# All three divisions of a softmax round moved to VectorE, behind the 32nd best

**Trace summary.** How to read it: one execution, slowest core, us unless ns; L and a number is a source line. 1 busy time by engine, 2 the same in 40 slices (tenths; PEclk the granted TensorE clock), 3 DMA queues, 4 the chain that set the end, 5 groups by cost and what they waited for, 6 DMA issues and landing times.

```text
span 957.1 us, 18470 instructions
## 1 busy us (share of the span) xinstructions
PE 902.5 (94%) x5132; PEld 691.4 (72%) x5133; DVE 673.5 (70%) x2379; ACT 642.3 (67%) x1462; POOL 656.1 (69%) x639
## 2 busy tenths in 40 slices
PE   5598999999999999999999999999999999999997
PEld 2254857668595776858677685957785998998996
DVE  6898899889898898978988888987612621251211
ACT  3698889789887889879897898877723322242221
POOL 7999998978987899878889789874562312222221
PEclk9999999999999999999999999999999999999999
DMA  7621212221121222122122212201043061106110
GB/s 245 211 58 46 59 43 70 96 71 52 58 59 42 69 59 69 44 61 65 43 61 56 64 49 68 59 26 35 26 138 110 13 222 65 44 33 231 54 55 33
DMA packets 69275, 70.88 MB, mean 74 GB/s; under 512 B 15456, under 2 KB 50560, under 8 KB 69184
## 3 DMA queue, kind: packets, MB, share of 16 engines
q1 hardware_dynamic: 65264, 59.44, 20.4%
q0 software_dynamic: 3920, 10.40, 3.4%
HBM read 59.05 MB, written 10.76 MB: 73 GB/s over the span
## 4 chain that ended last, share of the span: by engine, by line
PE 76%; ACT 11%; POOL 6%; issue 4%; DMA 1%; SPq 0%; DVE 0%; POOLq 0%; ACTq 0%
PE m_ps L1492 19%; PE m_ps L1574 11%; PE m_ps L1518 9%; PE s_ps L1557 7%; PE t_ps L1449 6%; PE m_ps L1506 6%; PE o_ps L1465 5%; PE s_ps L1432 3%; ACT probs L1004 3%; PE o_ps L1557 3%; POOL scores L846 2%; ACT probsT L1038 2%; PE s_ps L1426 2%; ACT below L986 1%; PE t_ps L1426 1%
## 5 line engine op out<-in xcount | busy, mean ns | idle before, releaser
L846 POOL TENSOR_TENSOR scores<-scores,below 128x576 f32<-128x576 f32 x144 | 182.9, 1290 | 88.7 <-ACT below L986 88.6
L1213 DVE MAX8 top<-upper 128x8 f32<-128x288 f32 x572 | 227.2, 447 | 0.3 <-issue 0.3
L1492 PE MATMUL m_ps<-xT,w_sb 128*128 128x192 f32 x1152 | 203.0, 329 | 3.5 <-ACT xT L1045 2.9
L1492 PEld LDWEIGHTS m_ps<-xT,w_sb 128*128 128x128 f32 x1152 | 185.3, 190 | 10.1 <-ACT xT L1045 6.4
L1215 DVE MATCH_REPLACE8 upper<-top,upper 128x288 f32<-128x288 f32 x429 | 185.8, 444 | 0.2 <-issue 0.2
L1038 ACT COPY probsT<-t_ps 128x384 f32<-128x384 f32 x240 | 107.6, 501 | 34.6 <-PE t_ps L1449 34.6
L1449 PEld LDWEIGHTS t_ps<-ident,probs 128*128 128x128 f32 x720 | 85.7, 141 | 49.3 <-ACT probsT L1038 23.6
L1449 PE MATMUL t_ps<-ident,probs 128*128 128x128 f32 x720 | 104.3, 276 | 15.8 <-ACT probsT L1038 15.1
L994 ACT ACTIVATE probs<-scores,shift 128x576 f32<-128x576 f32 x144 | 112.1, 787 | 10.4 <-issue 6.3
L1213 DVE MAX8 top<-lower 128x8 f32<-128x288 f32 x286 | 111.0, 445 | 0.0
L986 ACT ACTIVATE below<-scores,steep_kth 128x576 bf16<-128x576 f32 x144 | 109.3, 777 | 2.2
(11 more groups left out here) (214 smaller groups left out, 1703.6 us busy)
## 6 DMA issues: line engine op xcount, KB each, us to landing
k_sb<-keys_t SPq DMA_DIRECT2D x48, 288.0 KB, 2.6
v_sb<-values SPq DMA_DIRECT2D x48, 256.0 KB, 2.7
raw<-e_w SPq DMA_DIRECT2D x12, 1024.0 KB, 5.2
maxout_rows<-x_rows SPq DMA_DIRECT2D x18, 256.0 KB, 2.2
q_sb<-queries_t SPq DMA_DIRECT2D x48, 64.0 KB, 2.5
w_sb<-w SPq DMA_DIRECT2D x2, 1536.0 KB, 8.6
q_rest<-queries_t SPq DMA_DIRECT2D x96, 16.0 KB, 2.3
v_sb<-values SPq DMA_DIRECT2D x48, 32.0 KB, 2.7
```

What stands on the lines that cost most here:

```text
L846: nc.gpsimd.tensor_tensor(scores[:, r % RING, i, :], scores[:, r % RING, i, :], below[:, i, :], ALU.subtract).then_inc(masked_ready, 1)
L1213: nc.vector.max(best, src).then_inc(topk_step, 1)
L1492: ins = nc.tensor.matmul(dst[:, a * BLK:(a + 1) * BLK], w_sb[:, w, c, (first + a) * P:(first + a + 1) * P], xT[:, m % 2, c, b % SPAN * BLK ...
```

**Starting point.**

- time, median of 3 (lowest to highest): 958.43 us (957.02 to 960.77)
- profiled execution: time, span: 958.72 us, 957.1 us
- busy: PE, VectorE (DVE): 902.5 us (94%), 673.5 us (70%)
- busy: ScalarE (ACT), GpSimd (POOL): 642.3 us (67%), 656.1 us (69%)
- granted TensorE clock, mean: 0.995
- `kth` (L1261), 48 rows, first and last start: 23.1 us, 679.8 us
- VectorE MAX8 over 576 elements; over 288 (mean of one): 762 ns; 447 ns
- GpSimd division (L854), 50 rows, median: 753 ns
- GpSimd fold over 288 (L792, two forms), mean; subtraction over 576 (L846), mean: 1118 ns; 1290 ns
- chain that ended last, by engine: PE 76%, ACT 11%, POOL 6%, issue 4%

**Reference program.**

```python
def _attn_ref(q, k, v):                  # B, H, S, D = 4, 8, 576, 64
    scores = 1.0 / np.sqrt(D) * np.matmul(q, k.transpose(0, 1, 3, 2))
    kth = np.partition(scores, -32, axis=-1)[..., -32:-31]
    scores = np.where(scores >= kth, scores, -1000000000.0)
    attn = np.exp(scores - np.max(scores, axis=-1, keepdims=True))
    attn = attn / (np.sum(attn, axis=-1, keepdims=True) + 1e-09)
    return np.matmul(attn, v)

def reference(...):
    x = the heads of _attn_ref side by side, 2304 x 512
    x = np.maximum(np.maximum(x @ w1, x @ w2), x @ w3) @ w_out      # 512 -> 768 -> 512
    return the top expert of 8 (512 -> 1024 -> 512, relu) for each row, times its gate
```

**Patch.** VectorE makes sum and inverse of round r-1 behind `kth` of round r in every round, and then divides all three tiles itself. ScalarE divides nothing, GpSimd only the three tiles of the last round. PE's wait follows.

```diff
+GPSIMD_TILES = 0
-NEXT_ROUND = {"under2": 2, "exp0": 2, "exp1": 4, "exp2": 4, "divide1": 8, "divide2": 8}
+NEXT_ROUND = {"under2": 2, "exp0": 2, "exp1": 4, "exp2": 4}
@@ GpSimd
             def divide(r):
                 pool.wait_ge(inverses_ready, r + 1)
-                for i in range(GROUP if r == ROUNDS - 1 else 1):
+                for i in range(GROUP if r == ROUNDS - 1 else GPSIMD_TILES):
...
-                if in_range(r - 1):
+                if r == ROUNDS:
                     divide(r - 1)
@@ ScalarE
-                def divide(i):
-                    if r == ROUNDS - 1:
-                        return
-                    if i == 1:
-                        act.wait_ge(inverses_ready, r + 1)
-                    part = probs[:, r % PROB_BUFS, i, 0:SEQ]
-                    nc.scalar.mul(part, part, inverse[:, slot, i:i + 1]).then_inc(probs_divided, 1)
@@ VectorE
+            def divide(r):
+                dve.wait_ge(inverses_ready, r + 1)
+                for i in range(GPSIMD_TILES, GROUP):
+                    part = probs[:, r % PROB_BUFS, i, 0:SEQ]
+                    nc.vector.tensor_scalar(part, part, inverse[:, r % 2, i:i + 1], None, ALU.mult)\
+                      .then_inc(probs_divided, 1)
...
-                        if k == INVERSE_AT + 1 and i == 0 and r > LATE_SUMS:
-                            inverses(r - 1)
...
-                    if k == INVERSE_AT and r > LATE_SUMS:
-                        full_sums(r - 1)
...
                 nc.vector.tensor_reduce(kth[:, r % TOP_BUFS, :], smaller[:, :, :], AX.X, ALU.max).then_inc(kth_ready, 1)
-                if 1 <= r <= LATE_SUMS:
+                if r >= 1:
                     full_sums(r - 1)
                     inverses(r - 1)
+                    divide(r - 1)
@@ PE
                 if c == 0:
-                    pe.wait_ge(probs_ready, r + 1 if r < ROUNDS - 1 else ROUNDS + GROUP - 1)
-                    wait_apart(pe, passed, probs_divided, min(r + 1, ROUNDS - 1) * (GROUP - 1))
+                    early_rounds = min(r + 1, ROUNDS - 1)
+                    divided = early_rounds * GPSIMD_TILES + (GROUP if r == ROUNDS - 1 else 0)
+                    if divided > 0:
+                        wait_apart(pe, passed, probs_ready, divided)
+                    pe.wait_ge(probs_divided, early_rounds * (GROUP - GPSIMD_TILES))
```

More of the change, by code:

```diff
@@ L59 @@
 FOLD_OPS = 3
+GPSIMD_TILES = 0
 KEYS_OF_BATCH = PPB
 THIS_ROUND = {"scalars": 8, "under0": 8, "under1": 9}
-NEXT_ROUND = {"under2": 2, "exp0": 2, "exp1": 4, "exp2": 4, "divide1": 8, "divide2": 8}
+NEXT_ROUND = {"under2": 2, "exp0": 2, "exp1": 4, "exp2": 4}
 RECTIFY_AT = 8
-STEPS = ("scalars", "under0", "under1", "under2", "exp0", "exp1", "exp2", "divide1", "divide2")
-INVERSE_AT = 5
-LATE_SUMS = 2
+STEPS = ("scalars", "under0", "under1", "under2", "exp0", "exp1", "exp2")
 DIFFERENCES = (1, 1, 0, 0, 1, 1, 2, 2)
@@ L996, in exp @@
                                          accum_out=sums[:, slot, i, 0:1]).then_inc(exps_done, 1)
-                def divide(i):
-                    if r == ROUNDS - 1:
-                        return
-                    if i == 1:
-                        act.wait_ge(inverses_ready, r + 1)
-                    part = probs[:, r % PROB_BUFS, i, 0:SEQ]
-                    nc.scalar.mul(part, part, inverse[:, slot, i:i + 1]).then_inc(probs_divided, 1)
-                return [scalars] + [lambda i=i, f=f: f(i) for f in (under, exp) for i in range(GROUP)] \
-                    + [lambda i=i: divide(i) for i in range(1, GROUP)]
+                return [scalars] + [lambda i=i, f=f: f(i) for f in (under, exp) for i in range(GROUP)]
             def copy_scores(r, i):
```

**Estimate beforehand.** VectorE, close behind PE, was to need 13.9 to 14.8 us a round; 47 rounds from 23.1 us end at 676 to 719 against 679.8, saving 4 to adding 39 us. Leaning low with an allowance: +10 us, 968, range 946 to 1006.

**Effect.** Change in run time: +3.3%.

The changed kernel takes 990.61 us (989.58 to 991.86, 4 runs) against 959.5 us before in the same comparison: ratio 1.0328, 95% interval 1.03 to 1.0356, so 31 us slower. The profiled execution took 991.86 us with a span of 990.3 us.

The account below looks back on a forecast made before the run.

Parts of the forecast that it names:

- the last term of the sum: Attention rounds: leaning to the lower half, some added for rounds where PE or GpSimd still holds VectorE up: +10 us, 968.
- a wait for a GpSimd row: Slow-side rival, one chance in five: divisions wait for GpSimd rows of 1.1 to 1.3 us; 47 us more, about 1010.
- VectorE's own cost: Attention rounds: three divisions cost 1.1 to 2.0 us, serial steps some 0.3 more; VectorE's round becomes 13.9 to 14.8 us.
- the lower bound: VectorE's attention rounds: three divisions at 1.1 us, a round of 13.9 us, rounds ending at 676 us, saving 4 us.
- The wait for exponentials: VectorE in attention, 51.9 us between 100 and 600 us, about 1.4 us a round: moves behind kth and nearly disappears.
- The gain from relieving ScalarE and GpSimd: Each round: 1.34 us of divisions off ScalarE, 0.75 us off GpSimd; ScalarE's may take stalls off PE's chain.

**Why the prediction was wrong.**

**Direction and range.** It forecast slower, 968 us in a range of 946 to 1006; the kernel took 990.6 us against 959.5. The direction and the range held, the size did not: 10 us forecast, 31 measured.

**The main cause.** VectorE's divisions, in the form that the change gave them, did not get done while a GpSimd instruction ran (not one of the 141 lies wholly inside one), and were held behind such instructions for 31.9 us in all. Their 141 rows are busy 96.8 us, where 47 rounds at the unhindered 1.38 us make 64.9. One of them, in the first round of divisions, stood for 14.8 us behind twelve GpSimd instructions run without a pause; twelve later rounds lost 0.5 to 2.0 us each. All 28 long divisions end 313 to 321 ns behind the end of a GpSimd row. VectorE sets the pace of attention now, so all of it reached the end: the last 32nd best starts 32.8 us later. Three changes bear this out. With GpSimd made to wait once, for the three divisions of the first round, held time fell to 20.5 us and the time to 981.7 us. With GpSimd made to wait for the divisions in nearly every round as well, ahead of its subtractions, held time fell to 11.1 us and the time to 971.8 us. With the divisions in a slower form that also writes the sum of the row (809 ns instead of 515) no row was held, the rounds were alike at 14.87 us, and the time was 1002.3 us.

**The step that failed** is the last term of the sum, the allowance for rounds in which another engine still holds VectorE up: "+10 us", which makes the whole step from 958 to 968 us. The measured term is 31.9 us. The prediction named a wait for a GpSimd row, as a rival with a chance of one in five, and priced it at 1 us in every round, 47 us; its own sum had no more for such holds than the 10 us. In fact it struck about one round in four, 17.7 us in all, and once very hard, 14.2 us. The length of one GpSimd row, 1.1 to 1.3 us, which gave the rival its price, was not the bound in that case: the hold lasted a whole queue of such rows. (The rival's "about 1010" is also loosely added: 47 us lead from 958 to 1005 or from 968 to 1015.)

**How the divisions were held.** 26 of the 28 long divisions end right behind the one GpSimd row that was running when they started, and GpSimd's rows beside a division stretch in turn, from 0.80 to 1.02 us or from 1.28 to 1.49 us. The first division was held otherwise: its row starts at 39.29 us, and eleven GpSimd instructions that started later, from 40.53 us on, still ran ahead of it. In the form of `tensor_scalar` that also writes the sum of its row (809 ns) no division was held.

**Where the rest held.** VectorE's own cost was forecast at 1.1 to 2.0 us a round for three divisions and 13.9 to 14.8 us for the round; unhindered it was 1.29 us (0.43 start to start) and 13.95 us, near the lower bound, as the prediction leaned. That bound of 1.1 us takes a division over 576 elements at the 0.37 us of a pass over 288; no run shows such a division, and the changed kernel showed 0.43 us in its place. The wait for exponentials, 51.9 us between 100 and 600 us before, is gone, as forecast. The division takes 515 ns and the form that also writes its sum 809, and the 294 ns between them are near the 315 ns that MAX8 takes for 288 elements more, half of the 576 (447 ns over 288, 762 over 576). The periods of the changed kernel without the held time add up to 657.7 us from first to last 32nd best, against 656.8 before. As an estimate from these, load alone would have ended about level (0.9 us later), and 0.9 and 31.9 make the 32.8 us measured. In the two kernels in which GpSimd waits, the last 32nd best moved forward by as much as the held time fell (11.8 us for 11.4, 21.2 for 20.8), which fits this.

**The gain from relieving ScalarE and GpSimd** was paid away. With no divisions on any engine, and sum and inverse behind the 32nd best, the last 32nd best starts at 663.7 us, 16 us earlier than before; what the relief alone is worth was not parted. With the three passes on VectorE it starts 49 us later than that: 31.9 us by their being held, and 17 us by that part of their length which does not fill waits.

**Open.** Why the first division was held through twelve GpSimd instructions in a row, while nearly all later ones got in behind the one that was running, was not tried. No kernel ran with the divisions of 515 ns and nothing held.

**What to carry to other kernels.**

Before an elementwise pass moves to VectorE beside a busy GpSimd, ask whether its form is one that a GpSimd row holds up, as 28 of the 141 divisions were here, and none of those that also write their sum; if so, give it a price beyond its own length, for the rounds in which it meets a GpSimd row, and take GpSimd's longest unbroken stretch there as the worst case (here 14.6 us, from 39.17 to 53.73). Here 34 of 47 rounds lost nothing, twelve lost 0.5 to 2.0 us, and one lost 14.2 us. Place the pass where GpSimd waits anyway, or make GpSimd wait for it there: such waits took 19 us off the end, and GpSimd's idle time ahead of its subtractions stayed as it was (138.6 us against 139.7). And read the maximum beside the median: a mean of 742 ns hid rows of 515 ns and one of 14,756 ns.

**What the runs showed of the hardware.**

- A division held back shows as one long busy row (14,756 ns) on VectorE and as "issue" in the chain (14.01 us); no wait names GpSimd.
- GpSimd with an unbroken queue, from 39.17 to 53.73 us, kept a VectorE division out for twelve instructions in a row; the division was held 14.2 us.
- A held division (28 of 141) ended 313 to 321 ns behind the end of a GpSimd row, whether that row took 0.79 or 1.49 us.
- A width of 577 instead of 576, equal in source and destination, left the division as fast as it was: 517 ns against 515.
- The form with an accumulator costs 809 ns plus 83 ns for reading it, 0.74 us start to start against 0.43, and ran beside GpSimd without a hold; 47 of 141 lay wholly inside a GpSimd row.
